# Last pair of attention: second scores and the k-v products placed ahead of the mixture's first h, first tokens loaded ahead of a store

## The diff under test

On SyncE the load of the first tokens goes ahead of the store of pair 13, with its waits. On VectorE only the first of the three low halves is made before the first mask; the other two come behind it, and the tally with its verdict goes behind the scan of the states. On TensorE the second scores and the k-v products come first, then both chunks of h together, then the counting product.

```diff
             if i_is(n, NPAIR - 1):
                 wait_alone(sp, att_stored, (NPAIR - 3) * 64, carrier)
+                wait_alone(sp, a_turned, NPAIR * 2, carrier)
+                wait_alone(sp, range_seen, NPAIR, carrier)
+                first_tokens(sp, scratch, over)
             if not isinstance(n, int) or n >= 2:
                 wait_alone(sp, y_copied, n - 1, carrier)
                 store(n - 2)
-            if i_is(n, NPAIR - 1):
-
-                wait_alone(sp, a_turned, NPAIR * 2, carrier)
-                wait_alone(sp, range_seen, NPAIR, carrier)
-                first_tokens(sp, scratch, over)
...
             mm.then_inc(kt_turned, 1)
-            if i_is(n, NPAIR):
-                pe.wait_ge(w_lo, over.w_pieces)
-                pe.wait_ge(over.x_ready, over.x.shape[3])
-                first_h(nc, over, 0).then_inc(over.h_ready, 1)
...
             attention_products(p, range(4, NC))
             pe.wait_ge(ktok_ready, n)
-            if i_is(n, NPAIR):
-                pe.wait_ge(tally, 7)
-                nc.tensor.matmul(turn_k[0:1, 0, 0:1], okay[:, 4:5], ones[:], start=True, stop=True).then_inc(counted, 1)
...
             mm.then_inc(m_done, 1)
             if i_is(n, NPAIR):
+                pe.wait_ge(w_lo, over.w_pieces)
+                pe.wait_ge(over.x_ready, over.x.shape[3])
+                first_h(nc, over, 0).then_inc(over.h_ready, 1)
                 pe.wait_ge(rec_done, NPAIR)
                 first_h(nc, over, 1).then_inc(over.h_ready, 1)
+                pe.wait_ge(tally, 7)
+                nc.tensor.matmul(turn_k[0:1, 0, 0:1], okay[:, 4:5], ones[:], start=True, stop=True).then_inc(counted, 1)
...
             if i_is(n, NPAIR):
-
                 dve.wait_ge(kp_ready, NPAIR)
-                for kc in range(over.x.shape[3]):
-                    dve.wait_ge(over.xhi_done, kc + 1)
-                    nc.vector.tensor_tensor(over.x[:, 0, LO, kc, :], x0_of(over.work, *over.x.shape[3:])[:, kc, :],
-                                            over.x[:, 0, HI, kc, :].bitcast(F32), ALU.subtract).then_inc(over.x_ready, 1)
+                first_lo(0)
             wait(dve, y_done, m)
             dve.wait_ge(att_done, n * 2 - 1)
             mask(0, 4)
             if i_is(n, NPAIR):
-                tally_bounds()
+                for kc in range(1, over.x.shape[3]):
+                    first_lo(kc)
...
             mask(4, NC)
-            if i_is(n, NPAIR):
-                judge()
...
+            if i_is(n, NPAIR):
+                tally_bounds()
+                judge()
...
+        def first_lo(kc):
+
+            dve.wait_ge(over.xhi_done, kc + 1)
+            nc.vector.tensor_tensor(over.x[:, 0, LO, kc, :], x0_of(over.work, *over.x.shape[3:])[:, kc, :],
+                                    over.x[:, 0, HI, kc, :].bitcast(F32), ALU.subtract).then_inc(over.x_ready, 1)
```

## What the kernel has to compute

```
for t in range(S):                       # attention: 4 x 8 heads, 768 steps, 48 wide
    state = alpha[:, :, t, :, None] * state + einsum('bhd,bhe->bhde', k[:, :, t], v[:, :, t])
    y[:, :, t] = einsum('bhd,bhde->bhe', q[:, :, t], state)
x = y.transpose(0, 2, 1, 3).reshape(3072, 384)
h = x @ w_in                             # first mixture, 384 -> 2048
P = a[0] + a[1]*h + a[2]*h**2 + a[3]*h**3
Q = 1 + abs(b[0])*abs(h) + abs(b[1])*h**2
x = (P / (Q + 1e-6)) @ w_out             # 2048 -> 384
# second mixture: 384 -> 1024, softmax gate, layer norm, 1024 -> 384
```

## The kernel as it stood

| what | in the trace of before |
|---|---|
| TensorE busy, VectorE busy, ScalarE busy | 772.7 us (98%), 688.0 us (87%), 563.3 us (71%) |
| last pair: first scores, k turned (TensorE) | 136.35 for 1.16 us, 137.44 for 0.79 us |
| h of chunk 0, second scores, k-v products | 140.09 for 1.97 us, 141.99 for 1.23 us, 143.27 for 1.51 us |
| products of the masked scores, of the states | 147.89 for 1.78 us, 149.60 for 0.91 us |
| same second scores and k-v products, one pair earlier | 0.72 us, 0.90 us |
| ScalarE, chunk 0: square, absolute value, start of P | 142.10 to 143.63 us |
| VectorE: judge, then the sum for Q of chunk 0 | 143.87 for 0.14 us, 145.68 for 0.62 us |
| ScalarE: logarithm and exponential for 1/Q of chunk 0 | 146.33 to 147.40 us |
| ScalarE: the three of chunk 1, then the last y copied | 148.00 to 149.53 us, 150.56 for 0.81 us |
| ScalarE: first gate rounded (chunk 0) | 151.45 us |

### One profiled run, no edit

One profiled execution on the slowest core, in us unless ns is written; L12 is line 12 of the kernel. 1 busy time (PEld: TensorE's weight loads), 2 busy tenths in 40 slices (PEclk: granted clock), 3 DMA queues, 4 the chain that ended last, 5 costly groups with the idle time before them and its releaser, 6 DMA issues.

```text
span 789.4 us, 16107 instructions
## 1 busy us (share of the span) xinstructions
PE 772.7 (98%) x5403; PEld 723.4 (92%) x5403; DVE 688.0 (87%) x1252; ACT 563.3 (71%) x1139; POOL 309.2 (39%) x406
## 2 busy tenths in 40 slices
PE   8999999899999999999999999999999999999998
PEld 6788787798899999999999999999999999999988
DVE  7999999799998898889888988898889888988853
ACT  4555556588887786778777877787778777877643
POOL 5999998122223232323232323232323233323311
PEclk9999999899999999999999999999999999999999
DMA  9999998200100000000001000100010000000000
GB/s 213 230 261 250 249 256 222 61 1 1 31 1 1 23 29 11 1 28 23 10 0 37 13 10 0 40 10 10 1 39 10 10 8 2 11 11 12 1 20 31
DMA packets 93558, 42.96 MB, mean 54 GB/s; under 512 B 80648, under 2 KB 90448, under 8 KB 93520
## 3 DMA queue, kind: packets, MB, share of 16 engines
q1 hardware_dynamic: 88128, 28.77, 15.4%
q0 software_dynamic: 4592, 13.58, 5.9%
q10 hardware_dynamic: 800, 0.15, 0.1%
HBM read 33.04 MB, written 9.44 MB: 54 GB/s over the span
## 4 chain that ended last, share of the span: by engine, by line
PE 76%; DVE 15%; ACT 4%; issue 2%; DMA 1%; DVEq 0%; POOL 0%; SPq 0%; ACTq 0%; POOLq 0%
PE acc_ps L1223 22%; PE h_ps L1196 21%; PE y_ps L1179 12%; PE z_ps L1241 11%; DVE chunks_bp L553 3%; PE z_ps L1251 2%; DVE chunks_att L666 2%; PE chunks_y L427 2%; DVE work L1528 2%; DVE rec L1520 1%; PE chunks_ring L345 1%; DVE den L1516 1%; DVE chunks_rec L640 1%; DVE chunks_err L637 1%; ACT rec L1274 1%
## 5 line engine op out<-in xcount | busy, mean ns | idle before, releaser
L1402 POOL TENSOR_TENSOR g_lo<-work,g_hi 128x384 fp32r<-128x384 f32 x128 | 131.5, 1028 | 381.2 <-ACT g_hi L1346 380.6
L1196 PE MATMUL h_ps<-x,w 128*128 (+1 forms) x1134 | 223.0, 340 | 3.1 <-DVE work L1430 2.0
L1223 PE MATMUL acc_ps<-g_hi,w 128*128 128x384 f32 x768 | 218.3, 338 | 0.0
L1196 PEld LDWEIGHTS h_ps<-x,w 128*128 128x128 f32 x1134 | 199.0, 188 | 9.2 <-DVE work L1430 6.0
L1223 PEld LDWEIGHTS acc_ps<-g_hi,w 128*128 128x128 f32 x768 | 141.2, 188 | 0.3 <-POOL g_lo L1402 0.3
L1223 PE MATMUL acc_ps<-g_lo,w 128*128 128x384 f32 x384 | 129.6, 338 | 0.0
L1325 ACT ACTIVATE h<-h_ps 128x384 f32<-128x384 f32 x126 | 60.8, 482 | 91.3 <-PE h_ps L1196 91.3
L1423 DVE SCALAR_TENSOR_TENSOR den<-h,ncoef,den 128x384 f32<-128x384 f32 x128 | 78.5, 614 | 34.9 <-ACT den L1327 33.5
L1179 PE MATMUL y_ps<-w,lnT 128*128 128x384 f32 x528 | 100.0, 338 | 0.0
L1241 PE MATMUL z_ps<-w,x 128*128 128x512 f32 x396 | 99.1, 395 | 0.0
L1179 PEld LDWEIGHTS y_ps<-w,lnT 128*128 128x128 f32 x528 | 93.6, 188 | 1.9
(11 more groups left out here) (168 smaller groups left out, 1101.6 us busy)
## 6 DMA issues: line engine op xcount, KB each, us to landing
chunks_kin<-in_k_dram SPq DMA_DIRECT2D x32, 144.0 KB, 3.9
chunks_vin<-in_v_dram SPq DMA_DIRECT2D x16, 288.0 KB, 5.1
wstage<-in_moe_w_in_dram POOLq DMA_DIRECT2D x9, 512.0 KB, 5.1
attention_out<-solu SPq DMA_DIRECT2D x64, 72.0 KB, 2.7
out_dram<-ysb SPq DMA_DIRECT2D x24, 192.0 KB, 1.8
work<-in_alpha_dram SPq DMA_DIRECT2D x30, 144.0 KB, 4.3
chunks_qin<-in_q_dram POOLq DMA_DIRECT2D x28, 144.0 KB, 4.9
x<-attention_out SPq DMA_DIRECT2D x7, 576.0 KB, 3.8
```

What stands on the lines that cost most here:

```text
L1196: mm = nc.tensor.matmul(h_ps[:, s % 2, 0:TT], w1[:, wz, kc, s * P:(s + 1) * P], xs[:, xz, kc, :], start=(n == 0), stop=(n == 3 * KC - 1))
L1223: mm = nc.tensor.matmul(acc_ps[:, dc, 0:TT], w2[:, wz, f, dc * P:(dc + 1) * P], rhs, start=(f == 0 and n == 0), stop=(f == FC1 - 1 and n = ...
L1402: nc.gpsimd.tensor_tensor(g_lo[:, 1 - o, :], gate[:, 1 - o, :], g_hi[:, 1 - o, :].bitcast(F32), ALU.subtract).then_inc(glo_done, 1)
```

## Timing with the edit

Run time stayed within half a per cent, up by 0.37%.

The changed kernel takes 791.86 us in the median (789.18 to 798.89, 22 runs), against 788.68 us before (787.76 to 793.51, 22 runs). The ratio is 1.0037, with a 95% interval of 1.0024 to 1.0050: between 1.9 and 3.9 us slower. The profiled execution has a span of 791.3 us.

A forecast was written before the change was run, and what follows sets the result against it. Bound: the chain through VectorE's low halves, TensorE and ScalarE's last copy to the first gate, rounded near 153.2 us against 151.45, about 1.7 later, less 0.5 for the clock. Forecast 789.6 us, 8 in 10 between 785.9 and 791.0.

The forecast's parts named there:

- the tail: Behind the second chunk of h, verdict and then sum for Q must wait: some 4.9 us where 3.5 passed before.
- the terms given: Behind h: 0.6 us to start the sum for Q, 0.62 for it, 1.07 logarithm and exponential, 1.53 chunk 1, 0.81 copy.
- the step that took one execution for the usual one: In the last pair, VectorE's first low half takes 2.55 us instead of 0.55 again; the mask ends near 140.2.
- the pause and the low clock: TensorE idle from 138.23 to 140.3 us; after such a pause before, granted clock 0.50 until about 148.
- the likeliest case in front of the second chunk: Both chunks of h at the low clock, 3.25 us each; the second ends near 148.4 us, against 147.96 before.
- 0.5 us taken off for a clock that might return sooner: Deduction from the first gate's delay of about 1.7 us, should TensorE's clock return sooner.
- two cases: TensorE's pause and low clock recur, gate about 1.7 us later; or both vanish, time 786.3 us. Called nearly even.
- the strongest way to a time that is not slower: Weights land later, VectorE's first low half precedes GpSimd at 0.55 us, pause and low clock vanish: 786.3 us.
- the earlier load of the tokens: The load leaves about 1.3 us earlier, and ScalarE's rounding no longer waits for it.

## Review

### Why the prediction was wrong, though its direction was right

The main cause of the loss is the late verdict. The counting product was put behind both chunks of h on TensorE, VectorE judges only after it, and the sum for Q of the first chunk stands behind the judging in VectorE's program. At the full clock the first gate is then rounded 5.14 us after the second chunk of h has ended, where the old order takes 3.85 us; from the start of that sum to the gate it is 4.74 us in both orders, so all the difference lies in when the sum can start. Of the 1.9 us by which the traces at the full clock differ up to the gate, this tail makes 1.3. With nothing but the verdict moved, the old kernel showed the same 5.13 us, and took 790.75 us against 789.36 among the executions whose mean granted clock was full (0.999 or 1.000): 1.4 us slower. With the counting product moved between the two chunks, the changed kernel's tail fell to 3.62 us; 0.9 us of loss was left at the full clock, against 1.6 us with the product behind both chunks, a difference that the traces show (11.71 against 12.61 us from the last pair's first scores to the gate) and so few executions do not. The rest of the execution, 638.0 us from the first gate on in every trace, passes the delay on in full.

Point by point:

- Right in cause and nearly in size, wrong in path: the tail. Predicted were some 4.9 us behind the second chunk of h in place of 3.5 (the terms given add up to 4.63); measured were 5.14, at the full clock and at the low one alike. The terms ran through ScalarE, with chunk 1 and the last copy of y at the end. In the changed kernel that copy was over 0.89 us before the gate; what came last was VectorE, which after the sum for Q makes two passes for chunk 0, reads the verdict and branches on it (about 1 us without a pass), and makes three passes more. That the sizes agree so nearly is luck in part. The change was forecast 1.0 us slower, and the sign holds.
- Wrong, and what broke the forecast: the step that took one execution for the usual one, and so let the pause and the low clock stand on both sides of the difference. The trace of before had GpSimd's last subtraction of the weights running into VectorE's first low half (2.55 us instead of 0.55), a pause of 1.86 us on TensorE, and TensorE's granted clock at 0.50, the 1.2 GHz level, behind it. That execution took 791.46 us, 2.9 us over the median of 788.58 to which the difference was added. In another trace of before, at 789.87 us, GpSimd was done first, the low halves took 0.55 us each, and the clock stayed at 1.00; from the last pair's first scores to the gate 10.73 us passed, against 15.10 in the trace used. The changed kernel took 12.61 us at the full clock, and 15.63 in its first trace, with the low clock. The profile page had both numbers, the time of the profiled execution and the median; that they differed by more than the whole predicted effect was the warning.
- Wrong: the likeliest case in front of the second chunk. With the first scores started alike, the prediction had the second chunk end 0.4 us later than before, because the pause and the low clock would come again with both chunks of h at the low clock. At the full clock it ends 0.6 us later (7.47 against 6.88 us), and for another reason: the first h no longer begins at once, since the second scores wait 0.67 us for the first mask, which cannot start before the first scores are done. At the low clock it ends 1.1 us earlier than in the trace on hand (10.5 against 11.6). So 1.9 us of loss remain at the full clock (12.61 against 10.73 us to the gate), where the prediction, with 0.5 us taken off for a clock that might return sooner, added up to about 1.2 and forecast 1.0. (Its two cases, called nearly even, come to 789.8 and 786.3 us; the forecast of 789.6 is nearly the first alone.)
- Wrong: the strongest way to a time that is not slower. It needed a pause that the new order could remove. In the old order at the full clock there was none between k turned and h in one trace, and 0.19 us in another.
- Right: the earlier load of the tokens gains little. It left 1.25 us earlier against the last pair's first scores, as forecast; ScalarE still waited 0.55 us for it, where none was forecast (1.82 before). With the store put back ahead of it, the changed kernel stayed 1.6 us above before at the full clock.

TensorE's clock adds to this, but less surely. With the change's order of scores, products and h, 34 of 58 executions had a mean granted clock of 0.998 or less; with the old order it was 28 of 82. Such executions are 2 to 3 us longer. With TensorE's two pauses in the last pair filled by spare transposes, 1 of 12 was left, and the loss at the full clock stayed, 791.42 against 789.36 us. The trace of that one, at 0.998, has the full clock in the last pair and the low one near 45 us, while in all three traces at 0.996 it fell in the last pair. Counted at 0.997 or less, the shares are 29 of 58 with the new order and 10 of 82 with the old, and each of the two chips that ran both agrees: 11 of 24 against 6 of 47, and 6 of 12 against 4 of 35. With the pauses filled it is 0 of 12. So the pauses of the new order very likely bring the low clock more often; which of them, and why only in half of the executions, is not shown. An estimate from these numbers: about 1.6 us at the full clock, and 38 in 100 more executions at some 2.8 us, which is 1.1, come to 2.7 us; the measured interval is 1.9 to 3.9.

The Trainium skill (SBUF — State Buffer, Terms) says that VectorE and GpSimd share a pair of ports, held by one of them for a whole instruction while the other is blocked. The trace of before agrees: the low half that began 0.23 us after GpSimd's subtraction ended 0.42 us after it, and the page counted the whole 2.55 us as VectorE busy.

### What to carry to other kernels

When an instruction is moved later on one engine, follow everything that stands behind its consumer in the consumer's program: here a 0.19 us product held back a chain of ScalarE and VectorE that could have run beside TensorE's second chunk. Before a difference is added to a median, compare the profiled execution's own time with that median; if they differ by more than the effect, the trace shows another case than the one that is timed. And where runs spread by more than the effect, split them by something that each run reports, here the granted clock, and take a trace apart at a landmark ahead of the change and one behind it.

### What the runs showed of the hardware that was not expected

The same pauses of TensorE gave either clock. In the changed kernel TensorE stood still for 0.96 and 0.67 us in the last pair and the granted clock fell to 0.50 (142.0 to 144.7 us); with only the store put back the pauses were again 0.96 and 0.67 us, and the clock stayed full, with both chunks of h done in 3.43 us instead of 5.33. So did longer ones: behind a wait of 2.06 us for k the clock was 0.50 near 45 us in one trace, and behind a wait of 1.81 us for k it stayed at 1.00 in another. The Trainium skill (TensorE: Matmul & The Clock Gate, What you observe) says of the clock's rise that its moment varies from run to run. No run here times that rise; what these runs show is that whether the clock falls varies too.

Executions also differ ahead of the change: the last pair's first scores started between 136.35 and 140.51 us over the traces, after waits for loads and stores of earlier pairs that no kernel here had changed.
